# Order of TensorE's work in a slot of the first mixture: up product, the previous slot's down product, then the attention's share

**Trace summary.** How to read it: one execution, slowest core, us unless ns; L and a number is a source line. 1 busy time by engine, 2 the same in 40 slices (tenths; PEclk the granted TensorE clock), 3 DMA queues, 4 the chain that set the end, 5 groups by cost and what they waited for, 6 DMA issues and landing times.

```text
span 1346.4 us, 29525 instructions
## 1 busy us (share of the span) xinstructions
PE 1277.4 (95%) x12132; PEld 1070.9 (80%) x12132; DVE 704.1 (52%) x1149; ACT 513.4 (38%) x876; POOL 578.8 (43%) x624
## 2 busy tenths in 40 slices
PE   5779999999999999999999999999999989999997
PEld 5767878878778887788877887888778878888886
DVE  8735574556745466454664537522373355534442
ACT  3313433344423443234432344333443344534442
POOL 2374234854239442394435934344355223232322
PEclk7799999999999999899999999999999999999998
DMA  7163224533255332553325333245343304634410
GB/s 256 58 191 101 80 80 138 172 111 68 80 137 180 103 80 79 127 180 103 80 74 137 109 92 72 79 114 196 113 102 120 118 30 159 199 135 128 139 38 29
DMA packets 69313, 154.40 MB, mean 115 GB/s; under 512 B 12305, under 2 KB 28600, under 8 KB 67784
## 3 DMA queue, kind: packets, MB, share of 16 engines
q1 hardware_dynamic: 63976, 141.04, 35.3%
q0 software_dynamic: 4352, 10.45, 2.4%
q10 hardware_dynamic: 864, 1.18, 0.5%
HBM read 139.59 MB, written 11.28 MB: 112 GB/s over the span
## 4 chain that ended last, share of the span: by engine, by line
PE 83%; DVE 4%; issue 3%; DMA 2%; POOL 1%; ACT 1%; SPq 1%; DVEq 0%; POOLq 0%; ACTq 0%
PE bank L1318 10%; PE bank L1319 9%; PE bank L1320 9%; PE bank L1305 9%; PE bank L1307 9%; PE bank L1306 9%; PE bank L1637 7%; PE bank L1652 3%; PE bank L1659 3%; PE bank L1653 3%; PE bank L1273 2%; PE bank L1232 2%; PE bank L1645 2%; PE bank L1169 1%; DMA raw<-in_w_soft 1%
## 5 line engine op out<-in xcount | busy, mean ns | idle before, releaser
L461 POOL TENSOR_TENSOR wsl<-raw,wsh 128x768 fp32r<-128x768 f32 x134 | 247.1, 1845 | 447.1 <-ACT wsh L591 447.0
L864 DVE SCALAR_TENSOR_TENSOR hl<-bank,hh 128x512 fp32r<-128x512 f32 x192 | 132.5, 690 | 420.7 <-ACT hh L595 420.3
L595 ACT ACTIVATE hh<-bank 128x512 fp32r<-128x512 f32 x192 | 114.8, 598 | 579.9 <-PE bank L1307 579.9
L1318 PE MATMUL bank<-hh,wsh 128*128 128x512 f32 x576 | 237.9, 413 | 2.2 <-DVE tmp L894 1.7
L1305 PE MATMUL bank<-xhl,wsh 128*128 128x512 f32 x576 | 225.5, 392 | 12.6 <-DVE wsl L869 10.7
L1320 PE MATMUL bank<-hl,wsh 128*128 128x512 f32 x576 | 227.1, 394 | 0.0
L1319 PE MATMUL bank<-hh,wsl 128*128 128x512 f32 x576 | 227.0, 394 | 0.0
L1307 PE MATMUL bank<-xhl,wsl 128*128 128x512 f32 x576 | 224.8, 390 | 2.3 <-issue 2.3
L1306 PE MATMUL bank<-xhl,wsh 128*128 128x512 f32 x576 | 225.0, 391 | 0.0
L591 ACT ACTIVATE wsh<-raw 128x768 fp32r<-128x768 f32 x192 | 160.6, 838 | 26.5 <-DMA raw<-in_w_soft 26.3
L1305 PEld LDWEIGHTS bank<-xhl,wsh 128*128 128x128 f32 x576 | 108.7, 189 | 36.3 <-DVE wsl L869 11.1
(11 more groups left out here) (206 smaller groups left out, 1947.4 us busy)
## 6 DMA issues: line engine op xcount, KB each, us to landing
raw<-in_w_soft SPq DMA_DIRECT2D x192, 384.0 KB, 3.1
rawT<-in_w_top SPq DMA_DIRECT2D x64, 384.0 KB, 5.4
QP<-in_q SPq DMA_DIRECT2D x12, 512.0 KB, 9.6
pb<-p_scratch SPq DMA_DIRECT2D x24, 256.0 KB, 3.6
kT<-in_k SPq DMA_DIRECT2D x5, 1024.0 KB, 7.0
vN<-in_vn SPq DMA_DIRECT2D x6, 768.0 KB, 7.9
kN<-in_kn SPq DMA_DIRECT2D x6, 768.0 KB, 10.1
sq<-in_ks SPq DMA_DIRECT2D x5, 768.0 KB, 8.4
```

Source lines behind the costliest of these rows:

```text
L461: nc.gpsimd.tensor_tensor(wsl[:, n % WB, :], raw[:, n % RB, :], f32(wsh[:, n % WB, :]), ALU.subtract).then_inc(wlp_ok, 1)
L595: nc.scalar.activation(hh[:, n % 2, :], ps_h[n % 2][:, :], ACT.Relu).then_inc(hi_ok, 1)
L864: nc.vector.scalar_tensor_tensor(out=hl[:, n % 2, :], in0=ps_h[n % 2][:, :], scalar=0.0, in1=f32(hh[:, n % 2, :]), op0=ALU.max, op1=ALU.su ...
L1318: nc.tensor.matmul(o, wsh[:, w, cols], hh[:, n % 2, :], start=(f == 0), stop=False)
```

**Old kernel.**

| what | before |
|---|---|
| median of 3 runs | 1341.4 us (1341.03 to 1344.28) |
| the profiled execution's own time | 1348.2 us |
| its span in the profile | 1346.4 us |
| mean granted TensorE clock | 0.973 |
| PE busy | 1277.4 us, 95% of the span |
| DVE, ACT, POOL busy | 704.1, 513.4 and 578.8 us |

**Computes.**

```python
for t in range(S):                      # gated delta rule: 4 x 8 heads, S = 768, D = 48
    y[t] = q[t] @ state
    state += beta[t] * outer(k_n[t], v[t] - k_n[t] @ state)
x = y                                    # as 3072 rows of 384
for e in range(4):                       # first mixture: all four experts, 384 -> 1024 -> 384
    out += p[:, e] * (relu(x @ w1[e]) @ w2[e])
x = out
e = argmax(cosine(x, expert_emb) / tau)  # second mixture: one of eight experts for a row
out = softmax_gate * (relu(x @ w1[e]) @ w2[e])
```

**Modification.** In the loop over slots, the down product of slot n-1 is issued right after the up product of slot n, ahead of the attention's share, the routing's transposes and ranks, and the first gathered tile's turn. It was issued after all of these. Nothing changes on the other four engines, in the semaphores or in the buffers.

```diff
@@ -1389,6 +1389,8 @@
             t, s = divmod(n, SPT)
             a, c = att_slot(t, s), t + 1
             up(n)
+            if n:
+                down(n - 1)
             if c < NC:
                 if a == 2:
                     first_products(c)
@@ -1418,8 +1420,6 @@
                 pe.wait_ge(xl_ok, UN * NC)
                 pe.wait_ge(s_ok, UN * NC)
                 turn_x(pe, 0)
-            if n:
-                down(n - 1)
         down(NSTEP - 1)
```

**Effect.** Change in run time: -0.46%.

The changed kernel is faster by half a per cent. Its median is 1339.3 us (1335.1 to 1342.2, 13 runs) beside 1344.4 us for the kernel before on the same chips (1341.0 to 1351.0, 13 runs). The ratio is 0.9954 with a 95% interval of 0.994 to 0.9967, so the saving is 4.4 to 8 us, and 6.2 us in the middle (the two medians differ by 5.0 us). The 1341.4 us of the three runs shown ahead lay low in the kernel's own spread; the forecast time was reached partly by that luck, since the forecast saving was 2 us.

A forecast was written before the change was run, and what follows sets the result against it. TensorE was taken to bound the slots, its matmuls running back to back. Savings of 2.5 us (ranks) and 2 us (state) less 2.7 us (drain) gave about 2 us saved: 1339.5 us, between 1333 and 1347.

The forecast's parts named there:

- Only TensorE's waits can move: In the slots: no matmul is added or removed, so the change shifts only TensorE's idle time.
- The ranks: Four slots where TensorE waits 5.3 us for VectorE's choices: coming about 2.1 us later saves a counted 2.5 us.
- The state: Three slots waiting 2.1 us behind a drain: R should take 0.36 us, not 1.47, saving a counted 2 us.
- The drain: Expert-opening down products wait for VectorE's first drain multiply: 0.7 us in each of four slots, costing 2.7 us.
- The low part: `hl` is asked for one attention share earlier, but keeps some slack even behind the drain.
- The strongest way to the other side: At four or five drains, R stays 1.47 us and `hl` comes late: 2 us or more each, about 1348 us.
- The likeliest class: Whole kernel's time stays within 0.3% of the kernel before, chance 0.46.

The follow-up runs named there:

- run 12132: Not a follow-up run: the words say that all kernels execute 12132 matmuls.

**Why the prediction was right on the time and short on the gain.**

**The main cause.** The gain of the whole change, 6.2 us by the ratio of 0.9954, is the balance of three things. (1) Eight of the 192 slots hold a Gram share, the attention's products of keys with keys. They lose most of TensorE's stalls for instructions, and of the half-clock stretches behind them. With the new order in those eight slots alone the kernel took 1337.4 us, a ratio of 0.995 (0.9929 to 0.9971), while TensorE waited for VectorE before the ranks, the state and the openings as in the kernel before. With those eight put back in the changed kernel it took 1348.2 us, 1.001 (0.9991 to 1.003). Six slots, each with such a stall in some trace or right behind one, sum to 41.5 to 46.4 us in five traces with the old order there, and to 35.0 to 39.6 us in four with the new one in most or all of them. (2) The slots in which TensorE computes the routing's ranks are 4.5 us shorter, because 3.8 us of waiting for VectorE's choices are gone; with those slots alone in the new order the kernel had 0.9945 (0.9924 to 0.9966), 7.4 us less, of which the ranks' slots show 4.5. (3) The down products that open an expert's banks wait 4.6 us longer for the drain, while the state's waits, 2.1 us in the slots behind, are gone; together those slots are 3.7 us longer, since an opening slot grew by up to 0.4 us more than its wait. With the old order in just the opening slots the kernel had 0.9896 (0.9872 to 0.992). From the traces, two of each kernel: 4.5 saved in the ranks' group, 6.2 in the Gram group (43.8 less 37.6), 3.7 lost in the drain's: 7.0 us, inside the 4.4 to 8 us of the ratio.

**"Only TensorE's waits can move."** Right: its busy time is 1277.4 and 1278.4 us, and the slots that the order doesn't disturb are the same. But the sum then counted only the waits for VectorE. The profile also had 4.5 us of "issue" waits at a Gram matmul and 2.3 at an up matmul, and granted clocks of 0.72 and 0.86 around them. These were left out, at nothing and without a reason, and that is the step that failed. It is the largest term, some 6 us.

**The ranks, forecast 2.5 us.** Too small: the idle time fell from 5.3 to 1.5 us in every kernel with the new order there. The wait of 3.1 us in tile 1 fell to 1.3, and those of 0.4 and 1.6 us vanished. The ranks come 2.1 us later and the choices don't. In tile 4, where slot 9 holds a scan share and the choices were thought to move too, the wait of 0.4 us vanished as well. The group's slots gained 0.7 us beyond the idle time.

**The state, forecast 2 us.** Right: 2.1 us in three waits to none. The subtraction R, beside GpSimd's weight split before, is now behind it, and takes 0.36 us and not 1.47, as forecast. Its 40 executions sum to 16.0 us and not 54.5, which is more than the 26 us that VectorE is less busy, as some small instructions took longer (line 751 by 3.4 us in all); off the path that is worth nothing in itself. The Trainium skill, "GPSIMD Engine Reference", section Specifications, says that GpSimd's SBUF interfaces are shared with VectorE and names instructions with two SBUF inputs as contending; R has two, and the trace agrees: in the kernel before, 33 of the 40 took 0.64 us or more, and each of these ran beside a GpSimd weight split.

**The drain, forecast 2.7 us in four slots.** The four openings beside a full scan step measured 0.61, 0.62, 0.62 and 0.62 us where 0.7 was forecast, so the mechanism and its size were right. It missed two more openings. In slot 73 the down product waited 1.8 us, since the drain stood behind two transposes of the inverse, 2.04 us each (`back`, share 1), which had been hidden by the share between. In slot 137 it waited 0.4 us. The waits for the drain rose by 4.6 us, from 1.7 to 6.3.

**The low part keeps its slack.** Right: the waits for `hl` are 0.5 us in one place before and after. The strongest way to the other side, a late R and a late `hl` behind every drain, did not occur.

**The time.** 1339.5 us was forecast and 1339.3 measured, but from a kernel before that is 1344.4 us over 13 runs and not 1341.4. That the two times meet is luck: the low start, 3.0 us, hides most of a gain that was forecast at 2 us and came to 6.2. The likeliest class, no change beyond 0.3%, was wrong: the gain is 0.46%.

**Why the order matters in the Gram slots.** In the trace of the kernel before, the stall of slot 119 lies from 716.9 to 719.35 us, and the instruction queue moved one block meanwhile:

```profile
q8 instruction: 1, 0.02, 2.9%
```

That row is of the stretch 716.4 to 719.4; the transfer ended at 717.84. The nine traces have 33 stalls of 0.2 us or more in the loop over slots, and every one ended 1.3 to 1.7 us after such a transfer of 16 KB did. They also stand at fixed places. All kernels run 12132 matmuls, and each stall comes before number 2994, 4749, 4877, 6503, 6631, 8258 or 8385 (counted from 0). Three pairs of these are 127 or 128 matmuls apart, which with their weight loads are 256 instructions. So, by all that the traces show, TensorE was out of instructions there until the next block was in. The Trainium skill, "Runtime: NRT & Kernel Launch", section Instruction fetch mechanics, says that instructions come in blocks of 16 KiB by the engine's own DMA queue and that a boundary's cost is mostly hidden. Here it wasn't: 1.1 to 9.1 us of stalls in a run.

The Gram share uses up instructions fastest. The trace shows it as 128 small matmuls in 1.76 us (64 in the program, each shown as two), and a scan step as 64 in 1.39 us. Of the 128 matmuls ahead of number 4877, in slot 58, 4 have 512 columns in the old order and 13 in the new; ahead of number 6631, in slot 89, it is 1 and 10. The stall at 4877 stood in all five traces with the old order in slot 58 (0.4 to 0.9 us) and in none of the four with the new one. That at 6631 stood in all six with the old order in slot 89 (1.1 to 1.7 us) and in none of the three with the new one. Long matmuls of 0.23 us each among the small ones give the next block time to come in. This is read from the traces: no run moved a block's end or changed the number of instructions.

**What stays open.** The stall of slot 119 came with both orders, 2.4 to 3.5 us with the old one and 0.6 to 2.3 with the new, and what sets its length in an execution isn't shown; nor is what else the queues carry at the time. In slot 27 the stall came in both kernels that had the old order there and the new one in slots 16 to 25, and in neither trace of the kernel before, so what stands ahead counts too. And with the ranks' slots alone in the new order some 3 us of the gain lie outside these slots.

**What to carry to other kernels.**

When two pieces of work on the bounding engine are swapped, list all its idle time first, the "issue" rows and the half-clock stretches too, and not only the waits for other engines. A share between two products is a cushion for whatever the second one waits for: move it where the consumer has slack (the ranks) and leave it where the consumer stands directly behind a slow producer (the bank that a drain must free). Order can be chosen slot by slot: with the old order in the opening slots alone the gain went from 0.5% to 1%. Where a share of many small matmuls shows stalls, put the long matmuls ahead of it. And one trace is not enough for stalls: the waits for VectorE in the groups came back to 0.1 us, stalls only to some microseconds.

**What the runs showed of the hardware.**

TensorE stalled on issue for up to 3.5 us at a time in or just behind stretches of small matmuls, with nothing pending from another engine, and each of the 33 stalls ended 1.3 to 1.7 us after a 16 KB transfer of the instruction queue. Idle time can cost more than its length: during the wait before the ranks in slot 42, 1.3 to 3.1 us, or up to 1.2 us behind it, the granted clock fell to half (1.2 GHz) for 3.4 or 6.8 us in all nine traces, but not at the waits of 1.6 us in slot 170 and of 1.8 us in slot 73. Slot 27 grew by 4.1 us for a stall of 2.4 us, and slot 89 of the kernel before took 11.6 us in one execution, with 6.0 us at half clock, and 8.6 us in the next, with none. A VectorE subtraction of 128x192 with both inputs in SBUF took 0.36 us alone and mostly 1.4 to 1.5 beside a GpSimd weight split. Runs of one kernel spread over 5 to 14 us.
